# Hand-over between two MLPs: order of the first quads, weight tiles, batch loads, and inputs formed over four quads

### What does this kernel compute?

```python
# attention over 4 batches x 8 heads, 512 local + 32 global tokens, window 32 -> x [4, 544, 512]
def _moe_ref(x, g_ln, w_ch1, w_ch2):          # d_ff 2048
    xn = (x - mu) / np.sqrt(var + 1e-06) * g_ln
    return x + np.maximum(xn @ w_ch1, 0.0) @ w_ch2

def _moe2_ref(x, w_in, conv_w, w_out):        # d_ff 1024, kernel 3
    h = np.maximum(x @ w_in, 0.0)
    conv_out = sum(conv_w[k] * hp[:, k:k + S, :] for k in range(3))   # hp: h padded by one row at both ends
    gate = 1.0 / (1.0 + np.exp(-conv_out))
    return h * gate @ w_out
```

### Which lines change?

The DMA of batch 1's `y_raw` is issued ahead of the stores of the last four tiles. The four second-MLP down weight tiles are rounded at steps C0-7, C0-6, C0-4, C0-3 in place of C0-5 to C0-2. Product 1 of quad 0 goes ahead of the last down unit of the first MLP, which is cut in two around products 6 and 2. The transposes of the last four tiles and their copies move from quad 0 to quad 1. On VectorE the first two quads are written out by hand, with the last tiles' adds between the corner sums, and the `y_sum` and `x_low` of a batch are spread singly over four quads, the last two of them into the first quad that uses the batch. ScalarE runs one small sigmoid ahead of the loop, and its `x_high` calls go by three, three and one.

```diff
--- before.py
+++ after.py
@@ -178,7 +178,7 @@
 
 
 W_STEP = ([14, 18, 24, 25, 26, 28, 29, 30] + [72 + 2 * j for j in range(8)]
-          + [U0 + N1 + 6 + 7 * p for p in range(PAIRS)] + [C0 - 5 + i for i in range(PAIRS)])
+          + [U0 + N1 + 6 + 7 * p for p in range(PAIRS)] + [C0 - 7, C0 - 6, C0 - 4, C0 - 3])
 W_AT = {s: j for j, s in enumerate(W_STEP)}
 
 SUMS, DOWNS = 2 * HALF, 2 * HALF + PAIRS
@@ -563,11 +563,11 @@
                 if s == C0 - 11:
                     load_raw(0)
             for z in range(QUADS):
+                if z % PAIRS == 0 and z // PAIRS + 1 < BATCH:
+                    load_raw(z // PAIRS + 1)
                 if z == 0:
                     for q in range(after_chunk2(len(CH2) - 1), TILES):
                         store_y(q)
-                if z % PAIRS == 0 and z // PAIRS + 1 < BATCH:
-                    load_raw(z // PAIRS + 1)
                 if z % PAIRS == 2 and z > PAIRS:
                     for j in range(QT):
                         store_out(z // PAIRS - 1, j)
@@ -712,12 +712,12 @@
                                   x[:, KT * part + k, 0:width], k == 0 and i == 0, k == KT - 1 and i == 2)
                 last.then_inc(up_ok, 1)
 
-            def down(n):
+            def down(n, part=None):
                 c, tiles, f = unit(n)
                 pe.wait_ge(hlo_ok, n + 1)
                 hi, lo = h_parts(n)
                 first, final = f % HALF == 0, f % HALF == HALF - 1
-                for j in range(len(tiles)):
+                for j in part or range(len(tiles)):
                     if first:
                         if n == 0 and j == 0:
                             pe.wait_ge(bias_ok, 2 * (LAST_Y_SCORE + 1))
@@ -745,23 +745,28 @@
                                   k == 0 and n == 0, k == 1 and n == 2)
                 last.then_inc(prod_ok, 1)
 
-            def products_1_6_2(q):
+            def product_1(q):
                 if q < PAIRS:
                     pe.wait_ge(wlo_ok, SUMS + q + 1)
                 if q == 0:
-                    pe.wait_ge(hlo_ok, N1 + N2)
                     pe.wait_ge(o_ok, len(V_SEQ))
                 else:
                     pe.wait_ge(part_ok, 4 * (q - 1) + 3)
                 product(q, o_one, A11, B11)
-                if q > 0:
+
+            def products_6_2(q):
+                if q == 0:
+                    pe.wait_ge(hlo_ok, N1 + N2)
+                else:
                     pe.wait_ge(part_ok, 4 * (q - 1) + 4)
                 product(q, u_ps[0], S2, T2)
                 product(q, u_ps[1], A12, B21)
 
-            def products_5_7(q):
+            def product_5(q):
                 pe.wait_ge(p1_ok, q + 1)
                 product(q, o_one, S1, T1)
+
+            def product_7(q):
                 pe.wait_ge(part_ok, 4 * q + 1)
                 product(q, u_ps[0], S3, T3)
 
@@ -831,21 +836,28 @@
                     values(at(s, 6))
                 if 0 <= s - 1 - U0 < N1 + N2:
                     down(s - 1 - U0)
-            down(N1 + N2 - 1)
             ys = extras(C0)
             for z in range(QUADS + 2):
-                if z < QUADS:
-                    products_1_6_2(z)
-                if z == 0:
-                    extra_transposes(ys[0])
-                    extra_transposes(ys[1])
                 if z == QUADS + 1:
                     down_globals((0, 1, 2))
+                if z < QUADS:
+                    product_1(z)
+                if z == 0:
+                    down(N1 + N2 - 1, (0, 1))
+                if z < QUADS:
+                    products_6_2(z)
+                if z == 0:
+                    down(N1 + N2 - 1, (2, 3))
                 if z >= 2:
                     down_c(z - 2, (0,))
                 if z < QUADS:
-                    products_5_7(z)
-                if z == 0:
+                    product_5(z)
+                if z == 1:
+                    extra_transposes(ys[0])
+                    extra_transposes(ys[1])
+                if z < QUADS:
+                    product_7(z)
+                if z == 1:
                     extra_transposes(ys[2])
                     extra_transposes(ys[3])
                 if z >= 2:
@@ -1113,37 +1125,61 @@
                 for i in range(7):
                     if s == C0 - 5 + i // 2:
                         x_low(0, i)
-            for q in range(after_chunk2(len(CH2) - 1), TILES):
-                add_y(q, len(CH2) - 1)
             no_neighbours()
-            for z in range(QUADS + 1):
-                b, r = z // PAIRS + 1, z % PAIRS
-                prepare = []
-                if b < BATCH:
-                    prepare = [[(y_sum, 0), (y_sum, 1)], [(y_sum, 2), (y_sum, 3), (x_low, 0)],
-                               [(x_low, 1), (x_low, 2), (x_low, 3)], [(x_low, 4), (x_low, 5), (x_low, 6)]][r]
-                if z > 0:
-                    taps(z - 1, 0)
+            prepare = {(1, 1): [(y_sum, 1, 1)], (1, 2): [(y_sum, 1, 2)]}
+            for b in range(1, BATCH):
+                z = PAIRS * (b - 1)
+                if b > 1:
+                    prepare[z + 1, 0], prepare[z + 1, 1] = [(y_sum, b, 0)], [(y_sum, b, 1)]
+                    prepare[z + 1, 2] = [(y_sum, b, 2)]
+                prepare[z + 2, 0], prepare[z + 2, 1] = [(y_sum, b, 3)], [(x_low, b, 0)]
+                prepare[z + 2, 2], prepare[z + 3, 0] = [(x_low, b, 1)], [(x_low, b, 2)]
+                prepare[z + 3, 1], prepare[z + 3, 2] = [(x_low, b, 3)], [(x_low, b, 4)]
+                prepare[z + 4, 0], prepare[z + 4, 1] = [(x_low, b, 5)], [(x_low, b, 6)]
+
+            def prepared(z, n):
+                for step, b, i in prepare.get((z, n), []):
+                    step(b, i)
+
+            ys = list(range(after_chunk2(len(CH2) - 1), TILES))
+            parts_11_and_u2(0)
+            y_sum(1, 0)
+            add_y(ys[0], len(CH2) - 1)
+            add_y(ys[1], len(CH2) - 1)
+            part_u3(0)
+            parts_22_and_u4(0)
+            parts_12_and_21(0)
+            add_y(ys[2], len(CH2) - 1)
+            add_y(ys[3], len(CH2) - 1)
+            parts_11_and_u2(1)
+            taps(0, 0)
+            part_u3(1)
+            parts_22_and_u4(1)
+            taps(0, 1)
+            prepared(1, 1)
+            parts_12_and_21(1)
+            gate(0, 0)
+            low_g(0, 0)
+            gate(0, 1)
+            low_g(0, 1)
+            prepared(1, 2)
+            for z in range(2, QUADS + 1):
+                taps(z - 1, 0)
                 if z < QUADS:
                     parts_11_and_u2(z)
-                if z > 0:
-                    taps(z - 1, 1)
-                    gate(z - 1, 0)
-                if len(prepare) > 2:
-                    prepare[0][0](b, prepare[0][1])
+                taps(z - 1, 1)
+                gate(z - 1, 0)
+                prepared(z, 0)
                 if z < QUADS:
                     part_u3(z)
                     parts_22_and_u4(z)
-                if z > 0:
-                    gate(z - 1, 1)
-                    low_g(z - 1, 0)
-                    low_g(z - 1, 1)
-                if prepare:
-                    prepare[-2][0](b, prepare[-2][1])
+                gate(z - 1, 1)
+                low_g(z - 1, 0)
+                low_g(z - 1, 1)
+                prepared(z, 1)
                 if z < QUADS:
                     parts_12_and_21(z)
-                if prepare:
-                    prepare[-1][0](b, prepare[-1][1])
+                prepared(z, 2)
 
         @block.scalar
         def _(act):
@@ -1337,6 +1373,8 @@
                     if s == C0 - 6 + i // 2:
                         x_high(0, i)
             ys = extras(C0)
+            act.wait_ge(stat_ok, stats_before(BATCH) + 2)
+            nc.scalar.activation(nbias[:, 0, 0:1], minus_half[:, 0:1], ACT.Sigmoid)
             for z in range(QUADS + 3):
                 b, r = z // PAIRS + 1, z % PAIRS
                 done, last = divmod(z - 2, PAIRS)
@@ -1356,9 +1394,11 @@
                     high_g(z - 1, 0)
                 if 0 < z <= QUADS:
                     high_g(z - 1, 1)
-                if b < BATCH:
-                    for i in ((), (0, 1, 2), (3, 4), (5, 6))[r]:
+                if r in (2, 3) and b < BATCH:
+                    for i in ((0, 1, 2), (3, 4, 5))[r - 2]:
                         x_high(b, i)
+                if r == 0 and 1 < b <= BATCH:
+                    x_high(b - 1, 6)
                 if z >= 2 and last == PAIRS - 1:
                     for j in range(3):
                         read_y(done, j)
```

### What does the profiler show before the change?

One profiled execution on the slowest core, in us unless ns is written; L12 is line 12 of the kernel. 1 busy time (PEld: TensorE's weight loads), 2 busy tenths in 40 slices (PEclk: granted clock), 3 DMA queues, 4 the chain that ended last, 5 costly groups with the idle time before them and its releaser, 6 DMA issues.

```text
span 716.2 us, 14743 instructions
## 1 busy us (share of the span) xinstructions
PE 676.0 (94%) x6089; PEld 577.7 (81%) x6090; DVE 337.2 (47%) x882; ACT 283.6 (40%) x571; POOL 106.7 (15%) x98
## 2 busy tenths in 40 slices
PE   7679799999999999999999999999749989999997
PEld 4457688878888888999999988888649879888986
DVE  3666335443443442111222221323268878979772
ACT  5555343433443143221221212133246566475652
POOL 0115300000000034212222313205300000000000
PEclk9999999999999999999999999999979999999999
DMA  9999454746521155225136263422320110110102
GB/s 322 373 359 346 166 188 166 240 123 235 176 95 63 61 162 163 74 96 154 53 110 176 89 178 103 166 79 93 113 72 1 64 59 10 54 59 2 59 1 73
DMA packets 65746, 92.68 MB, mean 129 GB/s; under 512 B 6928, under 2 KB 44048, under 8 KB 65168
## 3 DMA queue, kind: packets, MB, share of 16 engines
q1 hardware_dynamic: 65312, 91.22, 37.9%
q10 hardware_dynamic: 368, 0.52, 0.3%
HBM read 66.57 MB, written 25.17 MB: 128 GB/s over the span
## 4 chain that ended last, share of the span: by engine, by line
PE 75%; DVE 8%; issue 5%; ACT 5%; DMA 4%; POOL 2%; SPq 0%; ACTq 0%; POOLq 0%
PE u_ps L584 31%; PE y_ps L584 23%; PE s_ps L584 12%; PE t_ps L635 4%; PE o_ps L584 4%; DVE cv L1056 2%; POOL w_lo L1389 2%; DMA two<-in_kq 2%; DVE cv L1062 2%; DVE rows L1026 1%; ACT cv L1275 1%; DMA w_raw<-in_wall 1%; DVE rows L1038 1%; ACT rows L1271 1%; DMA y_raw<-y_cols 1%
## 5 line engine op out<-in xcount | busy, mean ns | idle before, releaser
L983 DVE SCALAR_TENSOR_TENSOR hb<-u_ps,hb 128x384 fp32r<-128x384 f32 (+1 forms) x48 | 28.9, 602 | 172.0 <-ACT hb L1231 172.0
L584 PE MATMUL u_ps<-xn,w_hi 128*128 128x256 f32 x448 | 86.7, 291 | 5.1 <-POOL w_lo L1389 5.1
L1231 ACT ACTIVATE hb<-u_ps 128x384 fp32r<-128x384 f32 (+1 forms) x48 | 25.3, 527 | 166.7 <-PE u_ps L584 166.7
L584 PEld LDWEIGHTS u_ps<-xn,w_hi 128*128 128x128 f32 x448 | 71.5, 193 | 8.8 <-POOL w_lo L1389 5.7
L584 PE MATMUL u_ps<-xc,ws_hi 128*128 128x272 f32 x320 | 65.8, 300 | 11.6 <-DVE rows L1046 8.5
L584 PE MATMUL u_ps<-xb,w_hi 128*128 128x384 f32 (+1 forms) x256 | 72.2, 363 | 0.0
L983 DVE SCALAR_TENSOR_TENSOR h_lo<-u_ps,h_hi 128x256 fp32r<-128x256 f32 x56 | 23.8, 424 | 96.3 <-ACT h_hi L1231 96.3
L1389 POOL TENSOR_TENSOR w_lo<-w_raw,w_hi 128x512 fp32r<-128x512 f32 x36 | 47.0, 1327 | 124.4 <-ACT w_hi L1206 86.8
L584 PEld LDWEIGHTS u_ps<-xc,ws_hi 128*128 128x128 f32 x320 | 53.1, 197 | 14.5 <-DVE rows L1046 8.9
L584 PE MATMUL u_ps<-xn,w_lo 128*128 128x256 f32 x224 | 63.7, 285 | 0.0
L584 PE MATMUL y_ps<-w_hi,hb 128*128 128x512 f32 x192 | 60.9, 398 | 2.7 <-DVE hb L983 2.7
(11 more groups left out here) (141 smaller groups left out, 1396.8 us busy)
## 6 DMA issues: line engine op xcount, KB each, us to landing
vv<-in_vx SPq DMA_DIRECT2D x16, 1300.0 KB, 9.4
two<-in_kq SPq DMA_DIRECT2D x15, 704.0 KB, 8.7
w_raw<-in_wall SPq DMA_DIRECT2D x18, 512.0 KB, 5.4
xn_parts<-xn SPq DMA_DIRECT2D x14, 512.0 KB, 4.8
xb<-xn_parts SPq DMA_DIRECT2D x14, 512.0 KB, 7.0
y_first<-y_sb SPq DMA_DIRECT2D x17, 256.0 KB, 4.5
yl<-y_first SPq DMA_DIRECT2D x17, 256.0 KB, 3.9
xr<-x_rows SPq DMA_DIRECT2D x17, 256.0 KB, 3.5
```

What stands on the lines that cost most here:

```text
L584: return nc.tensor.matmul(out, lhsT, rhs, start=start, stop=stop)
L983: v.scalar_tensor_tensor(out=lo, in0=u_ps[n % 2][:, 0:width], scalar=0.0, in1=hi.bitcast(f32), op0=ALU.max, op1=ALU.subtract).then_inc(hlo ...
L1231: nc.scalar.activation(h_parts(n)[0], u_ps[n % 2][:, 0:width], ACT.Relu).then_inc(hhi_ok, 1)
```

### How long did it take before?

| | |
|---|---|
| median of 3 runs | 718.36 us |
| the profiled execution's own time | 718.04 us |
| its span in the trace | 716.2 us |
| TensorE matmul busy | 676.0 us (94%) |
| VectorE busy | 337.2 us (47%) |
| ScalarE busy | 283.6 us (40%) |
| GpSimd busy | 106.7 us (15%) |
| mean granted TensorE clock | 0.986 |

### What was expected?

The prediction took TensorE to bound the stage, its stops caused by the hand-over between the MLPs. Waits of 2.7 and 8.5 us plus clock of 2.3 and 1.7 gave 15.2 us, less 2.5: net 12.7, so 705.7 us, range 700.5 to 711.5.

### Faster or slower?

The kernel now needs 1.3% less time.

The changed kernel takes 709.55 us (median of four runs, 707.97 to 711.07) against 718.23 us before: a ratio of 0.9874, with a 95% interval of 0.9852 to 0.9896, or 7.5 to 10.6 us less. Its profiled execution took 707.97 us, with a span of 706.2 us, 10.0 us shorter than before.

The account below looks back on a forecast made before the run.

Parts of the forecast that it names:

- The gross gain: At the hand-over from first to second MLP: waits and low clock on TensorE's path taken back, 15.2 us together.
- 2.7 and 8.5 us of waits: TensorE's waits before the last down product (2.7 us) and behind corner sums of the first quads (8.5 us, longest 6.2) go.
- 4.0 us of low clock: Behind both long gaps, two 5 us stretches at 0.54 and 0.66 of full clock: 2.3 and 1.7 us taken back.
- the estimate of new waiting, 2.5 us: Last four transposes in quad 1 and a later first gated tile cost 2.5 us, a third of the load wait.
- The spreading itself brings little: In later quads TensorE is nearly full, so spreading the input preparation brings little; no size given.
- The prediction's way to a slower kernel, 721 us: Late low parts lose 4 us at each of three batch starts, quad 1 keeps its wait and low clock; slower: 0.05.

### Why was the prediction right in direction and range, and too high in its gain?

The forecast was 705.7 us, 12.7 us less, with a range of 700.5 to 711.5. Measured were 709.55 us and a gain of 7.5 to 10.6 us (10.0 us in the profiled span).

**The main cause: two late arrivals at the hand-over, of which the load of batch 1 is the larger in the traces.** In the kernel before, the load of batch 1 was queued behind the stores of the last four tiles, at 518.40 us. VectorE, working in order, stood 7.76 us before its first difference, and TensorE 6.2 us for the corner sum behind it. With only the load put ahead of the stores this wait is gone. From a mark just ahead of the hand-over (the low part of the next-to-last hidden tile) to the end, the profiled execution is 7.1 us shorter, 0.8 us of which is a weight tile that happened to land sooner; the timed ratio is 0.9924 (0.9895 to 0.9953). With only the second-MLP down weight tiles rounded earlier, by two steps for the first two and by one for the others, the 2.7 us wait before the last down product is gone: 3.0 us less from the mark to the end, timed ratio 0.9925 (0.9899 to 0.9952). The timed runs can't rank the two. Both together take 708.16 us, a ratio of 0.9856 (0.9818 to 0.9894), and the whole change 709.55 us, 0.9874 (0.9852 to 0.9896). From the mark to the first product of quad 3 the three traces say the same: 51.97 us before, 42.79 with the two edits, 42.63 with the whole change. So these two edits are the measured gain.

Why the order of a queue is worth so much: the load needs nothing of those stores, but each store waits for its tile. The four stores were issued from 512.86 to 518.29 us and the load straight behind the last, at 518.40; with only the order changed it was issued at 499.41. The Trainium skill (DMA: Bandwidth & Descriptors, Anatomy of one DMA) says that DMA engines do not wait on semaphores and that the waiting is done by the issuing sequencer before dispatch. By that a load behind a waiting store isn't even on its way, and the traces agree with these three times.

**The gross gain was well sized as a sum, in part by luck.** The prediction took back 2.7 and 8.5 us of waits and 4.0 us of low clock, 15.2 us. These lines of TensorE's timeline show the lead that came of it, first in the kernel before and then in the changed one (product 6 of quad 2, the first down product, product 1 of quad 3; the changed kernel's first down product is shown further down):

```profile
536.66 0.82 PE L584 MATMUL u_ps<-xc,ws_hi 128*128 128x272 f32 x2 [2.26 <-DVE rows L1046]
539.55 0.75 PE L584 MATMUL y_ps<-w_hi,hc 128*128 128x512 f32 x2
548.22 0.41 PE L584 MATMUL o_ps<-xc,ws_hi 128*128 128x272 f32 x2
```

```profile
522.53 0.52 PE L584 MATMUL u_ps<-xc,ws_hi 128*128 128x272 f32 x2
538.54 0.41 PE L584 MATMUL o_ps<-xc,ws_hi 128*128 128x272 f32 x2
```

At product 6 of quad 2 the changed kernel is 14.1 us ahead, with the same products done. It works through products 6 and 2 at a full clock in 1.8 us, where the kernel before, at a low one, took 2.9, so the lead reaches 15.3 us. But the terms are less exact than the sum. A wait of 1.2 us for another corner sum, at 532.56 us in the kernel before, went too and was not counted, and 0.3 us of the lead stands already at the mark. And of the 8.5 us only 6.2 belonged to the load: with the load moved alone, the other 2.3 us stay.

**The step that failed is the estimate of new waiting, 2.5 us.** It measures 5.6. TensorE stands 2.9 us for the first gated tile of the second MLP, and behind that stop the granted clock is 0.63 and 0.69 of full in two stretches of 5 us: from the first down product to product 1 of quad 3 it takes 11.36 us (527.18 to 538.54) where the kernel before took 8.67 (539.55 to 548.22), 2.7 us more for the same products. So the lead falls from 15.3 to 9.7 us, and it is still 10.0 us at the end. The 2.3 us wait of quad 2 and the low clock behind it, which the sum took back in full, in effect came back two products later as a wait for another tile, and the sum named no clock behind its new wait.

ScalarE of the changed kernel, timeline from 518 us, and TensorE's first down product:

```profile
518.84 0.59 ACT L1235 COPY yT<-t_ps 128x512 f32<-128x512 f32 x1 [1.17 <-DMA y_cols<-yT]
520.29 0.59 ACT L1235 COPY yT<-t_ps 128x512 f32<-128x512 f32 x1 [0.86 <-DMA y_cols<-yT]
520.78 1.21 ACT L1315 ACTIVATE cv<-cv 128x544 f32<-128x544 f32 x2
523.65 0.65 ACT L1327 CAST hc<-cv 128x544 fp32r<-128x544 f32 x1 [1.66 <-DMA y_cols<-yT]
525.72 0.65 ACT L1327 CAST hc<-cv 128x544 fp32r<-128x544 f32 x1 [1.43 <-DVE cv L1074]
...
527.18 1.22 PE L584 MATMUL y_ps<-w_hi,hc 128*128 128x512 f32 x2 [2.89 <-DVE hc L1079]
```

Read line by line, this looks as if the copies and their stores held the sigmoids, and the prediction blamed them for its new waiting. They don't decide it: with transposes and copies back in quad 0 the sigmoids no longer follow them, yet TensorE still stood 2.4 us at this place and 1.7 us more at another, the hand-over was no shorter (43.04 us from the mark to product 1 of quad 3, against 42.63), and the kernel took 710.86 us. Before this point TensorE has little of its own to do, because the down products begin only with the first gated tile, and relu, taps, sigmoid, gate and the two parts pass between ScalarE and VectorE one after the other. That this chain sets the moment fits both traces; it wasn't tried by shortening it.

**"The spreading itself brings little" was right, for another reason than the one given.** The prediction's reason was that TensorE is nearly full in the later quads. With the inputs of a batch formed as before, the changed kernel took 709.79 us. But the kernel before loses 5.9 us there, in two quads ahead of which ScalarE had three read-outs and three input copies, about 1.5 us of it by a low clock. The spreading removes these stalls and makes 6.4 us of new ones, about 2 us at each of three batch starts, where the last low part is formed behind gate and low parts in the quad that needs it. In the traces of the changed kernel with and without it, the spreading saves 2.9 us in quad 2 (16.99 against 19.87 us), where fewer input copies stand ahead of the copy of product 1, and costs 1.0 us over quads 3 to 15; the times, 0.2 us apart, show neither. The prediction's way to a slower kernel, 721 us, named the late batch starts at 4 us each; they exist and were half as long. With the copies un-bunched and every low part ahead of the batch the kernel took 706.70 us, 3.1 us less by the medians and with no single time in common (706.32 to 708.17 against 708.50 to 711.56, four runs each).

**What stays open.** The rewritten order of quads 0 and 1 brings no gain that shows: with it, and with the inputs formed as before, 709.79 us stands against 708.16 us for load and weight tiles only. It was not run without the early load, on which it depends. And the load moved by itself gave times from 709.63 to 714.17 us, a spread that the one trace, at the fast end, doesn't explain.

### What carries over to other kernels?

Look at what stands ahead of a load in its issue queue: a load that needs nothing of stores waiting for their data belongs in front of them. Here that and the earlier weight tiles gave the whole gain of a change that rewrote much more.

When you take back a wait, ask what TensorE does next; if the following stage still has to start up, a part of the lead becomes its wait; here the low clock went along with it. Work spread to fill idle places must still be done before its consumer: one operation too late at each batch start cost as much as the bunch that it broke up.

### What did the runs show of the hardware that was not expected?

The sigmoid's table load took 1.28 us in the kernel before, at 528.64, and the sigmoid started at 529.93, 0.01 us behind its end; the activation ahead of the load had ended at 528.62. The Trainium skill (ScalarE: Activation LUTs, What ACT_TABLE_LOAD costs) gives the load itself the same length, with 1.38 us of draining on top for each switch; neither ahead of the load nor between it and the sigmoid does this trace have such a time.

The first stage of the program took between 494.6 and 496.9 us to the same instruction in eight profiled kernels, with a full granted clock between 475 and 494 us in all of them. Differences of 1 to 2 us in this program are read from a mark close to the change, not from the span.

The clock did not answer alike to like stops. Two stops of 0.86 and 0.98 us in one quad were followed by a low clock in the kernel before (0.88 from 580 to 590 us) and by a full one in the changed kernel with its inputs formed as before, near 624 us; the quads took 14.72 and 13.18 us. A stop of about 2 us where batch 3 starts was followed by a full clock in the changed kernel and by 0.81 and 0.85 in the one with the transposes back in quad 0, which cost that one 1.6 us. So one trace each can't tell a gain of 1.5 us from the clock.
